# Order of the high and low matmuls in the turns of an output projection

### What does this kernel compute?

```python
w = softmax(weight_gen)                      # over 7 taps, per token and head
x = einsum('bshk,bskhg->bshg', w, x_unf)     # causal window of 7 tokens
xn = x / sqrt(mean(x * x) + 1e-6) * rms_g
g = xn @ w_gate                              # 192 -> 1536
val = xn @ w_val
return (g * sigmoid(g) * val) @ w_out        # 1536 -> 192
```

### What does the change do?

The matmuls of a turn are listed from a sequence of (part, block): first the high pairs of all its blocks, then the low pairs of all. In the turns with odd k this sequence is reversed, except where the blocks begin with block 0. The signal that the banks are left stands on the last pair of the new order. Before, each block had its high pair and then its low pair.

```diff
 def project_blocks(gs, k, left):
-    for g in gs:
-        for part in range(2):
-            for m in range(2):
+    order = [(part, g) for part in range(2) for g in gs]
+    if k % 2 and gs[0] > 0:
+        order.reverse()
+    for at, (part, g) in enumerate(order):
+        for m in range(2):
             j = 2 * (k % 2) + (k // 2 + m) % 2
             rows, cols = slice(m * DB, (m + 1) * DB), slice(j * P, (j + 1) * P)
             if part == 0:
-                nc.tensor.matmul(out_ps[:, j, 0:2 * D], h_hi[rows, g % HB, cols],
+                mm = nc.tensor.matmul(out_ps[:, j, 0:2 * D], h_hi[rows, g % HB, cols],
...
             else:
                 mm = nc.tensor.matmul(out_ps[:, j, 0:D], h_lo[rows, g % HB, cols], wo[rows, g, 0, :],
...
-                if g == gs[-1]:
-                    mm.then_inc(left, 1)
+            if at == len(order) - 1:
+                mm.then_inc(left, 1)
```

More of the change, by code:

```diff
@@ L1020, in project_blocks @@
             def project_blocks(gs, k, left):
-                for g in gs:
-                    for part in range(2):
-                        for m in range(2):
-                            j = 2 * (k % 2) + (k // 2 + m) % 2
-                            rows, cols = slice(m * DB, (m + 1) * DB), slice(j * P, (j + 1) * P)
-                            if part == 0:
-                                nc.tensor.matmul(out_ps[:, j, 0:2 * D], h_hi[rows, g % HB, cols],
[L1029 to L1033, removed]
-                                if g == gs[-1]:
-                                    mm.then_inc(left, 1)
+                order = [(part, g) for part in range(2) for g in gs]
[3 more added lines that the diff above has]
+                    for m in range(2):
+                        j = 2 * (k % 2) + (k // 2 + m) % 2
+                        rows, cols = slice(m * DB, (m + 1) * DB), slice(j * P, (j + 1) * P)
+                        if part == 0:
+                            mm = nc.tensor.matmul(out_ps[:, j, 0:2 * D], h_hi[rows, g % HB, cols],
+                                             wo[rows, g, :, :].rearrange("p a d -> p (a d)"),
+                                             start=(g == 0 and k < 2), stop=False, skip_group_check=True)
+                        else:
+                            mm = nc.tensor.matmul(out_ps[:, j, 0:D], h_lo[rows, g % HB, cols], wo[rows, g, 0, :],
+                                                  start=False, stop=(g == FB - 1 and k >= 2), skip_group_check=True)
+                        if at == len(order) - 1:
+                            mm.then_inc(left, 1)
             def project_ends(T, n, between=None):
```

### Where does the old version spend its time?

How to read it: one execution, slowest core, us unless ns; L and a number is a source line. 1 busy time by engine, 2 the same in 40 slices (tenths; PEclk the granted TensorE clock), 3 DMA queues, 4 the chain that set the end, 5 groups by cost and what they waited for, 6 DMA issues and landing times.

```text
span 1254.0 us, 31965 instructions
## 1 busy us (share of the span) xinstructions
PE 1244.6 (99%) x13200; PEld 1230.1 (98%) x13200; DVE 1009.8 (81%) x1501; ACT 624.2 (50%) x1264; POOL 46.3 (4%) x79
## 2 busy tenths in 40 slices
PE   8999999999999999999999999999999999999998
PEld 6999999999999999999999999999999999999998
DVE  8999988888888887888787787877887878888643
ACT  5555554645445555444564445544445454455543
POOL 2000000000000000000000000000000000000000
PEclk9999999999999999999999999999999999999999
DMA  9112223423443323433233434234433334341230
GB/s 265 73 45 65 76 59 96 114 80 99 109 108 89 108 83 105 112 97 101 81 99 108 109 89 115 76 104 113 108 90 88 93 105 108 93 118 43 74 76 14
DMA packets 71302, 118.73 MB, mean 95 GB/s; under 512 B 7614, under 2 KB 51007, under 8 KB 71035
## 3 DMA queue, kind: packets, MB, share of 16 engines
q1 hardware_dynamic: 70268, 114.53, 33.8%
q10 hardware_dynamic: 894, 2.20, 0.7%
HBM read 80.53 MB, written 33.82 MB: 91 GB/s over the span
## 4 chain that ended last, share of the span: by engine, by line
PE 94%; DVE 3%; issue 1%; ACT 1%; DMA 1%; POOL 0%; ACTq 0%; DVEq 0%
PE up_ps L989 60%; PE out_ps L1028 23%; PE out_ps L1032 10%; DVE h L838 1%; DMA x_first<-in_x 1%; DVE prod L264 0%; DVE h_lo L871 0%; PE out_ps L913 0%; ACT xn L478 0%; DVE xT L700 0%; DVE y L266 0%; ACT xn L505 0%; DVE y L264 0%; ACT taps L486 0%; POOL inv_rms L401 0%
## 5 line engine op out<-in xcount | busy, mean ns | idle before, releaser
L989 PE MATMUL up_ps<-xT,w_hi 64*128 64x512 f32 x4608 | 815.7, 389 | 2.2 <-DVE h L838 1.4
L989 PEld LDWEIGHTS up_ps<-xT,w_hi 64*128 64x128 f32 x4608 | 537.0, 184 | 8.5 <-issue 3.8
L989 PE MATMUL up_ps<-xT,w_lo 64*128 64x512 f32 x2304 | 508.0, 387 | 0.0
L1028 PE MATMUL out_ps<-wo,h_hi 64*128 64x384 f32 x3072 | 457.1, 353 | 0.1
L594 ACT ACTIVATE h_hi<-h 128x512 fp32r<-128x512 f32 x380 | 240.4, 633 | 404.5 <-DVE h L838 404.3
L1032 PE MATMUL out_ps<-wo,h_lo 64*128 64x192 f32 x3072 | 438.3, 247 | 0.0
L838 DVE TENSOR_TENSOR h<-up_ps,silu 128x512 f32<-128x512 f32 x384 | 264.5, 689 | 183.5 <-ACT silu L575 181.5
L1032 PEld LDWEIGHTS out_ps<-wo,h_lo 64*128 64x128 f32 x3072 | 369.9, 187 | 0.2
L1028 PEld LDWEIGHTS out_ps<-wo,h_hi 64*128 64x128 f32 x3072 | 365.0, 184 | 1.6 <-issue 0.5
L575 ACT ACTIVATE silu<-up_ps 128x512 f32<-128x512 f32 x384 | 226.5, 590 | 173.6 <-PE up_ps L989 170.1
L871 DVE TENSOR_TENSOR h_lo<-h,h_hi 128x512 fp32r<-128x512 f32 x384 | 262.6, 684 | 23.0 <-ACT h_hi L594 22.1
(11 more groups left out here) (94 smaller groups left out, 271.1 us busy)
## 6 DMA issues: line engine op xcount, KB each, us to landing
xT<-x_turned SPq DMA_DIRECT2D x162, 256.0 KB, 5.1
x_buf<-in_x SPq DMA_DIRECT2D x30, 960.0 KB, 4.8
x_turned<-raw SPq DMA_DIRECT2D x216, 96.0 KB, 2.0
result<-last SPq DMA_DIRECT2D x31, 384.0 KB, 2.4
taps<-in_weight_gen SPq DMA_DIRECT2D x1, 3136.0 KB, 19.4
xT<-xT SPq DMA_DIRECT2D x9, 256.0 KB, 3.8
raw<-in_moe_w_gate SPq DMA_DIRECT2D x6, 192.0 KB, 10.0
raw<-in_moe_w_val ACTq DMA_DIRECT2D x6, 192.0 KB, 10.5
```

The costliest lines, as they stand in the source:

```text
L989: mm = nc.tensor.matmul(ps[:, banks, :], w[rows, s, cols], xT[rows, t, s, part, :], start=(at == 0), stop=ends)
L1028: nc.tensor.matmul(out_ps[:, j, 0:2 * D], h_hi[rows, g % HB, cols], wo[rows, g, :, :].rearrange("p a d -> p (a d)"), start=(g == 0 and k < ...
```

### How long did it take before?

| what | before |
|---|---|
| time, median of 3 runs | 1256.06 us (1254.83 to 1256.54) |
| the profiled execution's own time, and its span | 1255.77 us, 1254.0 us |
| busy share: matmuls, weight loads, VectorE, ScalarE | 99%, 98%, 81%, 50% |
| granted TensorE clock | 1.00 |
| chain of waits, by engine | TensorE 94%, VectorE 3%, others under 2% each |
| chain, by line: L989 (up), L1028 (high), L1032 (low) | 60%, 23%, 10% |
| L1028, high matmuls: count, mean of one | 3072, 353 ns |
| L1032, low matmuls: count, mean of one | 3072, 247 ns |
| weight loads of L1028 and L1032: mean of one | 184 ns, 187 ns |

### What was expected?

TensorE was taken to bound the kernel. Turns stayed at 0.57 us; only the up pairs behind about 190 projections gained, 3 us in all or 1.5 if half, giving 1254 us, little changed, between 1244 and 1263.

### What happened to the run time?

New time over old: 1.007, so slower.

The changed kernel took 1264.32 us (median; 1263.90 to 1264.76), the kernel before 1255.86 us beside it: 1.007 of it, with a 95% interval of 1.0057 to 1.0082, so 8.5 us slower. The profiled execution's span is 1262.3 us against 1254.0 us.

A forecast was written before the change was run, and what follows sets the result against it.

The forecast's parts named there:

- The step that failed: Output projection: a turn of two highs and two lows takes 0.57 us before, after and reversed; only the up pairs change.
- the first up pairs were to lose 15 ns of delay: Up pairs behind a projection now ending on a high: 0.015 us less, 3 us over about 190 projections; half gives 1.5.
- a turn costs the same in any order: Projection turn: high 0.17 us, low 0.115 us, whoever follows, so 0.57 us alternating, sorted or reversed.
- TensorE sets the time: Whole kernel: matmuls occupy 99% of the span, the chain of waits lies on TensorE for 94%; only matmul order changes.
- The strongest way to slower: Six of a projection's eight lows stand before another low; 0.007 us more each gives 8 us, 1264 us; slower: chance 0.26.
- The way to faster: A low behind a low costs only 0.107 us of bare loading: 7 us gained, 1249 us; faster by over 0.2%: 0.37.
- The reading of two loads one after the other at 0.055 us: Weight loads of a pair: the second starts about 0.055 us after the first, so a pair of loads needs about 0.11 us.

### Why was the prediction wrong?

It gave 1254 us with a range of 1244 to 1263 us and thought no change and a gain equally likely; the kernel took 1264.3 us, 8.5 us more than the kernel before.

The main cause: putting pairs of equal width in rows of two and four, instead of a short pair after each long one, takes TensorE out of its settled rhythm. It cost 53 ns in each projection with reversed turns and 33 ns in the others, from 6367 ns for a projection with its 18 up pairs (the 512-column pairs behind it). That the sequence of widths counts, and not the order of reads by itself, is shown by two kernels with all projection pairs 384 columns wide: 1359.4 us in the old order and 1359.2 us in the new. Held the other way round, with the old order of reads and no load exposed, a projection and its up pairs run at the settled sum where the lows are 256 columns wide (6427 ns) and 67 ns above it where all pairs are 384 columns wide (6920 ns). A cost of the reads that shows only beside short pairs was not tried. Which part inside TensorE keeps the rhythm was not found.

- The step that failed: each pair was given one price, whatever stands before and behind it, so that a turn of two highs and two lows cost 0.57 us in any order and the up pairs could only gain, 15 ns at the projection's end. Counted with the wait for weights in the same place, the projection grew by 15 ns, for which nothing was charged, and the up pairs lost 38 ns instead of gaining 15.
- At the end, the first up pairs were to lose 15 ns of delay because a high, not a low, stands ahead of them. The first one did fall, from 253 to 237 ns. But 25 ns of the 253 is the wait for weights that moved into the projection; without it this pair rose by 9 ns, and the next eight rose in sum (233, 236, 224, 231, 236, 228, 233, 231 where before 232, 231 and then 227 stood). All but the first two up pairs stood outside the sum, since the change does not touch them. The gain was also charged for about 190 projections, though only some 160 end on a high.
- That a turn costs the same in any order was nearly right inside the projection. The lows cost nearly what was forecast: 112 ns behind a low, against 87 + 25 ns before. But a high behind a high took 174 to 176 ns, where 170 were put into the sum and 172 would be right for before.
- That TensorE sets the time, and that nothing but its order changes, held: matmuls fill 99% of the span after as before, with the same number of instructions.
- The strongest way to slower came to 1264 us, the measured time, 1 us beyond the range that was stated, but for a reason that did not hold; the match is luck. It charged 7 ns to each low behind a low, as a short pair with no long one to recover in. Those lows took no more than they did before with their wait, and with lows widened to 256 columns, as long as a load, the changed order still cost 7.45 us (1273.67 against 1266.22 us).
- The way to faster, a low behind a low at 0.107 us instead of the 0.115 of the sum, came to 1249 us, though its own terms give 6 x 190 x 0.008 = 9 us and 1247 us. Such a low took 112 ns, and this gain did not come.
- The reading of two loads one after the other at 0.055 us was wrong too, though its sum of 0.11 us was right: 0.055 us was the distance at which the two halves happened to run. By the distance from one load to the next, 108 to 112 ns in each half, each half's load takes about 110 ns by itself.
- Neither half of the change is harmless. Sorting alone took 1260.9 us and reversing alone 1259.8 us, against 1255.1 us, and they do not add up.

### What carries over to other kernels?

Where TensorE is the chain and its pairs differ in width, try first an order that alternates long with short, as was faster here at 192 and at 256 columns, and weigh a regrouping by the time from one projection to the next, with the following matmuls included: most of this loss, 38 of 53 ns, stood in instructions that the change did not touch. A sum of single durations was good to some 5 ns a pair here (a high took 174 to 176 ns for 170), which over 3,000 pairs is 15 us, more than such a change is worth. Before a wait is called a gain or a loss, see whether it has only moved to the neighbour.

### What did the runs show of the hardware that was not expected?

- After a change of width, matmul pairs whose loads are hidden can take up to nine pairs to come back to a constant distance. The 512-column pairs then go through the same series, 233, 236, 224, 231, 236, 228, 233, 231, 227 ns, or the end of it, in almost every kernel here; where 384 and 256 columns alternate, one pair of 232 ns is all that is left of it. With all projection pairs 384 columns wide these went 171, 175, 178, 185, 176, 182 and then stayed at 173.3, in either order.
- Settled pairs, each with its weight loads in the background, take 13.3 ns beside 0.417 ns a column. The Trainium skill's page "TensorE: Matmul & The Clock Gate", section "Back-to-back issue gap", gives N/2.4 + 2.5 ns at the full clock for the isolated matmul, without a stream of loads. For 512 columns that would be 216 ns; here, with the loads, 226.7 ns stand.
- The distance between the two halves of the rows (3 to 57 ns) keeps its value for hundreds of us. The busy share of the weight loads goes with it and the time does not: in the kernel before, undisturbed projections took 2250 to 2251 ns at each distance, while the loads filled 88% of a stretch at 4 ns (112 to 130 us) and all of one at 57 ns (140 to 160 us).
